# Second phase: five tiles of 512 tokens and two of 258 with zero columns in the token stream, and the convolution one step behind the up products

### What does this kernel compute?

```python
def _moe2_ref(x, w_in, conv_w, w_out):            # second block, d_model 384, d_ff 1024
    B, S, D_ff = (*x.shape[:2], w_in.shape[1])    # B 4, S 768
    K = conv_w.shape[0]                           # 3 taps
    h = np.maximum(x @ w_in, 0.0)
    pad = K // 2
    hp = np.concatenate([np.zeros((B, pad, D_ff)), h, np.zeros((B, pad, D_ff))], axis=1)
    conv_out = np.zeros_like(h)
    for k in range(K):
        conv_out += conv_w[k][None, None, :] * hp[:, k:k + S, :]
    gate = 1.0 / (1.0 + np.exp(-conv_out))
    return (h * gate @ w_out).astype(np.float32)

def reference(**kwargs):
    ...
    x = attention(q, k, v, f_logit)               # gated linear attention, 8 heads of 48
    x = layernorm_mlp(x, g_ln, w_ch1, w_ch2)      # x + relu(norm(x) @ w1) @ w2, width 1536
    return _moe2_ref(x, w_in, conv_w, w_out)
```

### What was edited?

The token stream in `x2d` gets a zero column before, between and behind the four batches (3,077 columns), written once by a transfer of its own. So the convolution no longer treats batch borders apart, and a tile is any window of the stream: five tiles of 512 columns and two of 258 instead of six of 512. A tile's convolution is taken over the window shifted one column to the left, so that it needs no column of the next tile, and follows the up product of the same token in the same turn; the lag of a tile, the mixed order of the end and the turns without an up product are gone, but for the last three. When the line buffer wraps, ScalarE copies two columns. The output has 3,076 columns, those between the batches being dropped on the host.

```diff
@@ -48,11 +48,12 @@
 PREPS = LEVELS + 1
 AHEAD, REST, WHOLE = slice(0, 1), slice(1, NC), slice(0, NC)
 WCH = 768
-TOKENS = B * S
-TB_, NT = 512, 6
+STREAM = B * (S + 1) + 1
+TB_ = 512
+WIDTHS = [TB_] * 5 + [258, 258]
+NT = len(WIDTHS)
 THIRDS = 3
-BLOCK = TB_ // 2
-LINE = THIRDS * TB_ + 3
+LINE = THIRDS * TB_ + 2
...
@@ -119,27 +121,14 @@
     def __init__(self, n):
         self.n, self.par, self.third = n, n % 2, n % THIRDS
         self.first, self.last = n == 0, n == NT - 1
-        self.at = n * TB_
-        self.col = 1 + self.third * TB_ + self.third // 2
-
-    def open(self):
-
-        return self.third < THIRDS - 1 and not self.last
-
-    def tokens(self, row):
-
-        if self.third != 1:
-            return row[:, 0:TB_]
-        return row[:, 0:2 * (BLOCK + 1)].rearrange("p (two m) -> p two m", two=2)[:, :, 0:BLOCK]
-
-    def flat(self, row):
-
-        return row.rearrange("p (two m) -> p two m", two=2) if self.third == 1 else row
+        self.begin, self.T = 1 + sum(WIDTHS[:n]), WIDTHS[n]
+        self.at = self.begin - 1
+        self.col = self.third * TB_
 
 
 def window(x2d, t):
 
-    return x2d[:, :, t.at:t.at + TB_]
+    return x2d[:, :, t.begin:t.begin + t.T]
 
 
...
@@ -224,7 +213,7 @@
         W2H = sb("W2H", [P, G1, DM], F32R)
         W2L = sb("W2L", [P, G1, DM], F32R)
...
-        GAP = sb("GAP", [P, 1])
+        GAP = sb("GAP", [P, KT, B + 1])
...
@@ -503,7 +492,7 @@
             def store(u):
 
                 sp.wait_ge(x2_ready, u.count(KT, 2 * KT))
-                at = u.batch() * S + u.half * T
+                at = 1 + u.batch() * (S + 1) + u.half * T
                 sp.dma_start(x2d[:, :, at:at + T], X2[u.par][:]).then_inc(x2_out[u.par], 16)
 
             for dst, src, got in ((F, f, f_ahead), (K[0], k, k_ahead), (Q[0], q, q_ahead)):
...
@@ -514,6 +503,8 @@
             for (name, arg), where in LOADS:
                 load[name](Unit(0, int(where)), arg)
             store(Unit(0, 0))
+            sp.wait_ge(gap_zero, 1)
+            sp.dma_start(x2d[:, :, 0:STREAM:S + 1], GAP[:], allow_slow_non_contiguous=True).then_inc(nxt.gap_out, 16)
             for i in range(1, NU - 1):
                 mlp, ends, tree = Unit(0, i), Unit(0, i + 1), Unit(0, i + 2)
                 load_near(ends, 1)
...
@@ -542,11 +533,12 @@
                 sp.dma_start(wstage(j), src).then_inc(nxt.wb_in[j % 2], 16)
                 if j == 1:
                     sp.dma_start(nxt.CW[:], cw).then_inc(nxt.cw_in, 16)
+                    sp.wait_ge(nxt.gap_out, 16)
                     for i in range(2):
                         sp.wait_ge(x2_out[i], 16 * B)
-                    sp.dma_start(nxt.XB[0][:], window(x2d, Tile(0))).then_inc(nxt.xb_in[0], 16)
+                    sp.dma_start(nxt.XB[0][:, :, 0:Tile(0).T], window(x2d, Tile(0))).then_inc(nxt.xb_in[0], 16)
             sp.wait_ge(nxt.wbl_ready, len(nxt.WJ))
-            sp.dma_start(nxt.XB[1][:], window(x2d, Tile(1))).then_inc(nxt.xb_in[1], 16)
+            sp.dma_start(nxt.XB[1][:, :, 0:Tile(1).T], window(x2d, Tile(1))).then_inc(nxt.xb_in[1], 16)
             store(Unit(0, NU - 1))
...
@@ -1219,64 +1211,36 @@
 
             return 16 * (t.n // 2 + more)
 
-        MIXED = [4, 4, 5, 4, 4, 5, 4, 5, 4, 4, 5, 4, 5, 5, 5, 5]
-        ORDER = [(n, g) for n in range(NT - 2) for g in range(G2)]
-        ORDER += [(n, MIXED[:i].count(n)) for i, n in enumerate(MIXED)]
-        PLACE = {step: i for i, step in enumerate(ORDER)}
-
-        def place(t, g):
-
-            return PLACE[t.n, g]
-
-        def h_line(t, g, tap):
-
-            return t.tokens(HB[:, g, t.col - 1 + tap:])
+        def h_row(t, g, tap):
+            return HB[:, g, t.col + tap:t.col + tap + t.T]
 
         def walk(parts):
 
-            def do(name, t, g):
-                if name in parts:
-                    parts[name](t, g)
-
-            def behind(name, i):
-                if 0 <= i < len(ORDER):
-                    n, g = ORDER[i]
-                    do(name, TILES[n], g)
-
-            def turn_of(i, up):
-                behind("gate", i - 2)
-                behind("conv", i - 1)
-                if up is not None:
-                    do("up", *up)
-                behind("taps", i)
-                behind("down", i - LAG)
-                if 0 < i - LAG <= len(ORDER) and ORDER[i - LAG - 1][1] == G2 - 1:
-                    do("evac", TILES[ORDER[i - LAG - 1][0]], 0)
-
-            i = 0
-            for t in TILES:
-                for g in range(G2):
-                    if t.first:
-                        do("up", t, g)
-                    else:
-                        turn_of(i, (t, g))
-                        i += 1
-                        if i < len(ORDER) and ORDER[i][0] == NT - 1 and t.last:
-                            turn_of(i, None)
-                            i += 1
-                    if SPLIT_AT <= g < SPLIT_AT + KT and not t.last:
-                        do("split", TILES[t.n + 1], g - SPLIT_AT)
-            for more in range(i, len(ORDER) + LAG + 1):
-                turn_of(more, None)
+            def do(name, i):
+                if name in parts and 0 <= i < NT * G2:
+                    parts[name](TILES[i // G2], i % G2)
+
+            for i in range(NT * G2 + LAG):
+                t, g = i // G2, i % G2
+                do("gate", i - 2)
+                do("conv", i - 1)
+                do("up", i)
+                do("taps", i)
+                do("down", i - LAG)
+                if g == LAG and 0 < t < NT:
+                    do("evac", t * G2 - 1)
+                if SPLIT_AT <= g < SPLIT_AT + KT and t < NT - 1 and "split" in parts:
+                    parts["split"](TILES[t + 1], g - SPLIT_AT)
+            do("evac", NT * G2 - 1)
 
         def sync(sp):
             def load(t):
                 sp.wait_ge(xbl_ready, nth(t, KT, -KT))
-                sp.dma_start(XB[t.par][:], window(x2d, t)).then_inc(xb_in[t.par], 16)
+                sp.dma_start(XB[t.par][:, :, 0:t.T], window(x2d, t)).then_inc(xb_in[t.par], 16)
 
...
@@ -1299,44 +1263,49 @@
                     act.wait_ge(xb_in[t.par], turn(t, 1))
                     if t.n > 1:
                         act.wait_ge(up2_done, nth(t, G2, -G2))
-                nc.scalar.copy(XBH[t.par][:, d], XB[t.par][:, d]).then_inc(xbh_ready, 1)
+                nc.scalar.copy(XBH[t.par][:, d, 0:t.T], XB[t.par][:, d, 0:t.T]).then_inc(xbh_ready, 1)
 
             def up(t, g):
                 act.wait_ge(up2_done, nth(t, G2, g + 1))
                 if t.n >= THIRDS:
-                    act.wait_ge(hg_ready, place(TILES[t.n - 2], g) + 1)
-                nc.scalar.activation(h_line(t, g, 1), t.flat(ub[g % 2][:, 0:TB_]), ACT.Relu).then_inc(h_ready, 1)
+                    act.wait_ge(hg_ready, nth(t, G2, g + 1 - 2 * G2))
+                if t.n >= THIRDS and t.third == 0:
+                    act.wait_ge(h_ready, nth(t, G2, g + 1 - G2))
+                    end = TILES[t.n - 1].col + TILES[t.n - 1].T
+                    nc.scalar.copy(HB[:, g, 0:2], HB[:, g, end:end + 2])
+                at = t.col + 2
+                nc.scalar.activation(HB[:, g, at:at + t.T], ub[g % 2][:, 0:t.T], ACT.Relu).then_inc(h_ready, 1)
 
             def taps(t, g):
-                i = place(t, g)
+                i = nth(t, G2, g)
                 if i == 0:
                     act.wait_ge(zero_ready, 1)
                 act.wait_ge(h_ready, nth(t, G2, g + 1))
                 if i >= RT:
                     act.wait_ge(glo_ready, i - RT + 1)
-                nc.scalar.activation(t.flat(TB[:, i % RT]), h_line(t, g, 0), ACT.Copy,
+                nc.scalar.activation(TB[:, i % RT, 0:t.T], h_row(t, g, 0), ACT.Copy,
                                      scale=CW[:, g, 0:1]).then_inc(tap0_ready, 1)
 
...
@@ -1347,39 +1316,36 @@
                 dve.wait_ge(xbh_ready, nth(t, KT, d + 1))
                 if t.n > 1 and d == 0:
                     dve.wait_ge(up2_done, nth(t, G2, -G2))
-                nc.vector.tensor_tensor(XBL[t.par][:, d], XB[t.par][:, d],
-                                        XBH[t.par][:, d].bitcast(F32), ALU.subtract).then_inc(xbl_ready, 1)
+                nc.vector.tensor_tensor(XBL[t.par][:, d, 0:t.T], XB[t.par][:, d, 0:t.T],
+                                        XBH[t.par][:, d, 0:t.T].bitcast(F32), ALU.subtract).then_inc(xbl_ready, 1)
 
             def zero():
                 dve.wait_ge(up2_done, 1)
-                for at in (0, TB_ + BLOCK + 1):
-                    nc.vector.memset(HB[:, :, at:at + 1], 0.0)
-                nc.vector.memset(HB[:, :, LINE - 1:LINE], 0.0).then_inc(zero_ready, 1)
+                nc.vector.memset(HB[:, :, 0:2], 0.0).then_inc(zero_ready, 1)
 
             def taps(t, g):
-                i = place(t, g)
+                i = nth(t, G2, g)
                 if i == 0:
                     zero()
                     dve.wait_ge(zero_ready, 1)
                 dve.wait_ge(tap0_ready, i + 1)
```

(56 more changed lines are left out.)

### Where does the old version spend its time?

How to read it: one execution, slowest core, us unless ns; L and a number is a source line. 1 busy time by engine, 2 the same in 40 slices (tenths; PEclk the granted TensorE clock), 3 DMA queues, 4 the chain that set the end, 5 groups by cost and what they waited for, 6 DMA issues and landing times.

```text
span 705.6 us, 20779 instructions
## 1 busy us (share of the span) xinstructions
PE 683.2 (97%) x9086; PEld 612.9 (87%) x9086; DVE 510.1 (72%) x958; ACT 300.9 (43%) x569; POOL 150.6 (21%) x173
## 2 busy tenths in 40 slices
PE   5898999999999999999999999999999999999996
PEld 4677989899999999999999999999878888888884
DVE  5998988689588778778868854435058676759885
ACT  3373721521521431341342242234257665757765
POOL 5112013333253145244224423300000000000000
PEclk9999999999999999999999999999999999999999
DMA  8534320423422432242242112054200112020102
GB/s 334 205 103 146 106 102 3 182 91 116 167 92 103 129 142 104 103 170 103 93 163 75 59 40 107 4 171 123 88 1 0 44 47 80 10 90 1 46 0 90
DMA packets 20490, 67.60 MB, mean 96 GB/s; under 512 B 1840, under 2 KB 7472, under 8 KB 20400
## 3 DMA queue, kind: packets, MB, share of 16 engines
q1 hardware_dynamic: 20400, 66.28, 26.9%
HBM read 56.83 MB, written 9.44 MB: 94 GB/s over the span
## 4 chain that ended last, share of the span: by engine, by line
PE 89%; DVE 6%; issue 2%; ACT 2%; DMA 1%; SPq 0%; DVEq 0%; ACTq 0%
PE bank L1146 15%; PE bank L1148 14%; PE bank L1147 14%; PE bank L1392 8%; PE bank L1394 8%; PE bank L1393 8%; PE bank L1039 7%; PE bank L1085 3%; PE bank L1079 2%; DVE TB L1368 2%; PE bank L1130 1%; PE bank L1055 1%; PE bank L1116 1%; PE bank L1031 1%; PE bank L1140 1%
## 5 line engine op out<-in xcount | busy, mean ns | idle before, releaser
L707 ACT ACTIVATE HHI<-bank 128x384 fp32r<-128x384 f32 x96 | 47.2, 492 | 172.0 <-PE bank L1148 171.9
L1146 PE MATMUL bank<-XH,W1H 128*128 128x384 f32 x288 | 100.3, 348 | 0.8 <-DVE XL L936 0.8
L1146 PE MATMUL bank<-HHI,W2H 128*128 128x384 f32 x288 | 99.0, 344 | 0.0
L1148 PE MATMUL bank<-HHI,W2L 128*128 128x384 f32 x288 | 96.6, 335 | 1.2 <-issue 1.2
L1147 PE MATMUL bank<-HLO,W2H 128*128 128x384 f32 x288 | 96.6, 336 | 0.6 <-issue 0.6
L1148 PE MATMUL bank<-XH,W1L 128*128 128x384 f32 x288 | 96.6, 335 | 0.0
L1147 PE MATMUL bank<-XL,W1H 128*128 128x384 f32 x288 | 96.5, 335 | 0.0
L1368 DVE SCALAR_TENSOR_TENSOR TB<-HB,CW,TB 128x512 f32<-128x512 f32 x96 | 72.2, 752 | 27.7 <-ACT TB L1317 26.0
L940 DVE SCALAR_TENSOR_TENSOR HLO<-bank,HHI 128x384 fp32r<-128x384 f32 x96 | 53.1, 555 | 50.6 <-ACT HHI L707 49.5
L1039 PEld LDWEIGHTS bank<-Q,K 48*64 48x64 f32 (+4 forms) x3840 | 53.2, 127 | 17.4 <-issue 17.3
L1039 PE MATMUL bank<-Q,K 48*64 48x32 f32 (+4 forms) x3840 | 58.2, 213 | 6.5 <-DVE AT L841 2.9
(11 more groups left out here) (135 smaller groups left out, 1321.5 us busy)
## 6 DMA issues: line engine op xcount, KB each, us to landing
NEAR<-near SPq DMA_DIRECT2D x21, 960.0 KB, 4.8
K<-k SPq DMA_DIRECT2D x7, 768.0 KB, 5.9
F<-f SPq DMA_DIRECT2D x7, 768.0 KB, 7.2
Q<-q SPq DMA_DIRECT2D x7, 768.0 KB, 5.3
V<-v SPq DMA_DIRECT2D x8, 576.0 KB, 6.4
x2d<-X SPq DMA_DIRECT2D x8, 576.0 KB, 3.4
XB<-x2d SPq DMA_DIRECT2D x6, 768.0 KB, 6.2
out<-OB SPq DMA_DIRECT2D x5, 768.0 KB, 4.4
```

The costliest lines, as they stand in the source:

```text
L707: nc.scalar.activation(HHI[:, g % RA], ub[g % 2][:, 0:T], ACT.Relu).then_inc(hh_ready, 1)
L1146: mm(dst, ah, bh, start=start, stop=False, **kw)
L1148: return mm(dst, al, bh, start=False, stop=stop, **kw)
```

### How long did it take before?

| | before |
|---|---|
| median of three runs | 709.75 us (709.03 to 714.52) |
| profiled execution | 707.31 us, span 705.6 us |
| PE busy | 683.2 us, 97% of the span, 9086 matmuls |
| DVE busy | 510.1 us, 72% |
| ACT busy | 300.9 us, 43% |
| chain that ended last | PE 89%, DVE 6%, ACT 2% |
| granted TensorE clock | 0.997 of full |
| first and last matmul of the second phase | start at 498.67 and about 702 us |

### What was expected?

TensorE was taken to bound the second phase. 3.3 us for matmuls, about 2.5 for ScalarE and VectorE and 0.6 at the start, less about 2.5 at the end, gave some 4 us slower: 713.5 us, between 709.0 and 720.0.

### What happened to the run time?

Slower: a run takes 0.75% more time than it did.

The changed kernel takes 714.66 us (median of 13 runs, 713.48 to 715.63) for 709.75 us before: 1.0075 times, 95% interval 1.0061 to 1.0088; the medians differ by 4.9 us.

A forecast was written before the change was run, and what follows sets the result against it.

The forecast's parts named there:

- The short matmuls: Short tiles of the second phase: 288 matmuls at 0.125 us take 36.0 us for 32.7, or 3.3 us more.
- The ring through ScalarE and VectorE: Short tiles: one token's sigmoid, relu and three taps take about 2.45 us, over a TensorE turn of 2.25.
- What the ring cost: Sixteen short-tile turns can cost 3 us, splits and evictions one or two more, part hidden; about 2.5 us in the sum.
- the three turns of lead: TensorE's lead in the second phase, said to hide part of the splits' and evictions' cost; no size of its own.
- The start: Start of the second phase: only three up products precede the first down product, losing about 0.6 us.
- The end: Last turns of the second phase: closer convolution and smaller last tile save about 2.5 us of waits for the gated product.
- The other way out: Second phase: short matmuls take half the time, elementwise work overlaps as before, only the end's waits count; 708 us, no chance given.

### Why was the prediction right in its number, and where its sum was not?

The prediction said 713.5 us, some 4 us slower; measured were 714.66, 4.9 us slower. The main cause is the pair of short tiles. With six tiles of 512 columns instead, all else as changed, the kernel took 709.04 us for 714.66, and the second phase was 5.5 us shorter. The closer convolution itself won what it could: with wide tiles the waits of the last down products, 3.5 us before, are gone. The short tiles gave that back and more, and the down products lost 2.4 us through an address.

The prediction's sum was: 3.3 us for more and shorter matmuls, 2.5 for the ring, 0.6 at the start, less 2.5 for the waits at the end. A token is here one group of 128 channels of a tile, and the ring is the work on a token that ScalarE and VectorE hand to each other: sigmoid, relu, one tap, two more taps, then the next sigmoid. Point by point:

- **The short matmuls.** The prediction counted 144 matmuls more (288 at 0.125 us for 144 at 0.227) as 3.3 us. They ran at 0.120 us, nine in 1.08: 32 groups make 34.6 us, for 33.1 us of the sixteen wide groups that they replace. That is 1.4 us, and less than half of the term. Right in kind, too large: the part of a matmul that does not shrink with its columns is only about 0.01 us (an estimate, from 0.120 us at 258 columns and 0.227 at 512, in a straight line).
- **The ring through ScalarE and VectorE.** The prediction put it at 2.45 us per short token, over a turn of TensorE of 2.25. It measured 2.32 us in the first short tile and 2.41 in the second, and TensorE's turn 2.16. This is the mechanism that decided: TensorE runs ahead, hardly waits for most of the short stretch, and pays at the end, where the last down products stand waiting 1.07 and 1.06 us for their input, with smaller waits around them. With the third tap left out in the short tiles, and every matmul kept, the kernel took 709.45 us for 714.66, and the second phase lost 4.2 us.
- **What the ring cost.** The prediction counted 3 us for sixteen turns and one or two for the splits and evictions among them, and took 2.5 in all because the three turns of lead would hide part. The raw parts were nearly right. In the trace thirteen steps from a sigmoid at 674.76 us to one at 707.07 take 32.3 us, where thirteen turns of TensorE take 28.1: 4.2 us more. Of these 1.4 arise in one step, 3.72 us long for 2.32, in which ScalarE copies out the wide tile before (1.54 us). The waits behind the first down product came to 4.0 us. So the step that failed is the deduction: the lead put the waits off to the end and hid almost none of them, and the term was 2.5 for about 4.
- **The start.** It was to lose 0.6 us, since only three up products stand ahead of the first down product. Its waits went from 0.9 to 1.3 us: right in kind, a little too large.
- **The end.** The prediction took off 2.5 us for the waits of the last turns. That gain is real, and larger: the waits behind the first down product were 3.5 us before and 0.0 with six wide tiles, where the ring fits under TensorE's turn. In the changed kernel the ring of the short tiles put 4.0 us in their place. Ring less end was to be nothing, and was 0.5 us.
- **What was missed.** The line buffer became shorter by one element in each of eight rows, which moved the buffers behind it by 32 bytes. From there the down products of 512 columns took 2.10 us for 2.04, which makes 2.4 us in 40. Moving the buffers back in the changed kernel brought 712.29 us for 714.66, and moving them in the kernel before cost it 712.64 us for 709.37. The stretch from the last matmul to the end, which the sum left out, grew by 0.3 us.

The measured parts, 1.4 for the matmuls, 2.4 for the address, 0.4 at the start, 0.5 for ring less end and 0.3 behind the last matmul, make 5.0 us for a second phase that became 4.8 longer. That the prediction came within 1.2 us of the measured time is partly luck: the short matmuls were taken 1.9 us too dear, the address, 2.4 us, was not seen, and the ring and the gain at the end were both too small.

The other way out that the prediction named, 708 us with the ring overlapping as in wide tiles, did not come. At half the columns the operations of ScalarE and VectorE keep 62 to 72% of their time (a tap on VectorE 489 ns for 752; a straight line through the two leaves about 0.22 us that does not depend on the width, an estimate), while the matmuls fall to 51 to 53%.

### What carries over to other kernels?

Before cutting a tile in two, compare by form how much of its time each engine's operation keeps: here matmuls halve (0.233 to 0.120 us) and elementwise operations do not, so a ring that fitted under TensorE's turn, 3.4 us under 4.2, no longer does, 2.4 over 2.16. Some turns of lead put the waits for such a ring off to the end, and here took almost nothing off them; look for the ring in the last turns and in the distance between the starts of one operation, not in the average share of busy time, which for VectorE was 72% before and after. And when a run of equal matmuls changes its pace with no wait in it, compare the addresses of the buffers as well; here 32 bytes were worth 2 to 3 us.

### What did the runs show of the hardware?

The start address of the streamed operand shows in the pace of matmuls of float32r with 512 columns: 0.227 us each with the buffers 32 bytes past a multiple of 64, 0.233 at a multiple of 64, by 32 unused bytes in either kernel. The up products, whose inputs start at a multiple of 64 in all six kernels, took 0.233 throughout. With 258 columns no difference was seen: 0.120 us at both addresses while the granted clock was full. Only these two offsets were run. What lies behind it, and whether the place of the weights counts too, was not tried and stays open.

The Trainium skill's page "SBUF — State Buffer", section "SBUF: two separate sides", says that TensorE never waits on another engine at its port. The traces agree as far as they go: the pace changed with the address while the neighbours' work stayed the same.

The Trainium skill's page "TensorE: Matmul & The Clock Gate", section "Back-to-back issue gap", gives about 131 ns for a sustained matmul of 512 columns with its weight load, and N/2.4 + 2.5 ns for a single one, which would be 216 ns at 512 columns and 110 at 258. In these traces the sustained pace was 227 to 233 and 120 ns, so the first figure does not hold for this kernel's float32r products, and the second is 10 to 17 ns short.
